# Splitting one subtraction, moving two, and loading the next tokens later in an attention and feed-forward kernel

## The diff under test

The low part of the gated hidden operand was one subtraction over four blocks. It becomes one over three blocks, in the old place, and one over the last block, which, while gate and value units alternate, stands behind the C22 of the next gate unit. C11 waits for the three-block part alone, and the write of C21 for the last block. The low part of the projection's first piece moves behind the last value unit, directly ahead of its C22, and the second piece's moves behind its C21. The load of the next group's tokens stands one unit later in SyncE's order, and so behind the first two pieces of the first expert.

```diff
@@ c11: what it waits for
             elif kind(n) == "gate":
-                dve.wait_ge(h_lo, gv)
+                dve.wait_ge(h_lo3, gv)
             elif n % UNITS == 2 * GUNITS:
-                dve.wait_ge(h_lo, gv)
+                dve.wait_ge(h_lo3, gv)
@@ gated_21
             dve.wait_ge(g21_ok, gv + 1)
+            if gv % GUNITS:
+                dve.wait_ge(h_lo, gv)
             nc.vector.tensor_tensor(cb[:, 3, :], bank(n, "a"), gate[:, 3, :], ALU.mult).then_inc(v21_ok, 1)
 
-        def hidden_lo(n):
+        def hidden_lo(n, blocks, ok):
             gv, up = pair_of(n)
             dve.wait_ge(h_hi, gv + 1)
-            nc.vector.tensor_tensor(hl[:, gv % GUNITS, :, :], cb[:, :, :], hh[:, gv % GUNITS, :, :].bitcast(F32),
-                                    ALU.subtract).then_inc(h_lo, 1)
+            nc.vector.tensor_tensor(hl[:, gv % GUNITS, blocks, :], cb[:, blocks, :],
+                                    hh[:, gv % GUNITS, blocks, :].bitcast(F32), ALU.subtract).then_inc(ok, 1)
+
+        def hidden_lo_123(n):
+
+            hidden_lo(n, slice(0, 3), h_lo3)
+
+        def hidden_lo_4(n):
+            hidden_lo(n, slice(3, 4), h_lo)
@@ dve_unit
             if before:
                 c22(n - 1)
+                if kind(n - 1) == "gate" and n % UNITS >= 2:
+                    hidden_lo_4(n - 2)
                 if kind(n - 1) == "val":
                     gated_rest(n - 1)
...
             if before and kind(n - 1) == "val":
-                hidden_lo(n - 1)
+                hidden_lo_123(n - 1)
             c11(n)
             c12(n)
@@ SyncE, over the units j of a group
-                    if j == 2 * GUNITS + 1 and s + 1 < SUPERS:
+                    if j == 2 * GUNITS + 2 and s + 1 < SUPERS:
                         sp.wait_ge(x_lo, XSPLITS * (2 * s + 1))
                         load_xb(sp, s + 1)
@@ VectorE, from the last value unit to the projection
                     dve_unit(n0 + j)
-                    if j >= 2 * GUNITS - 2:
-                        lo_piece(c0 + j - 2 * GUNITS + 2)
+                lo_piece(c0)
                 c22(n0 + 2 * GUNITS - 1)
                 gated_rest(n0 + 2 * GUNITS - 1)
                 gated_21(n0 + 2 * GUNITS - 1)
-                hidden_lo(n0 + 2 * GUNITS - 1)
+                lo_piece(c0 + 1)
+                hidden_lo_123(n0 + 2 * GUNITS - 1)
+                hidden_lo_4(n0 + 2 * GUNITS - 1)
```

More of the change, by code:

```diff
@@ L495, in build @@
         g21_ok, grest_ok = sem("g21_ok"), sem("grest_ok")
-        v21_ok, h_hi, h_lo = sem("v21_ok"), sem("h_hi"), sem("h_lo")
+        v21_ok, h_hi, h_lo3, h_lo = sem("v21_ok"), sem("h_hi"), sem("h_lo3"), sem("h_lo")
         r21_hi, r21_lo, rr_hi, rr_lo = sem("r21_hi"), sem("r21_lo"), sem("rr_hi"), sem("rr_lo")
```

## The computation

```
attn:  B, H, S, D = 4, 8, 576, 64; scores masked by 64x64 blocks (block_i >= block_j), softmax, times v
x   :  attention output as 2304 x 512
moe :  x = (sigmoid(x @ w_gate) * (x @ w_val)) @ w_out          # 512 -> 1536 -> 512
moe2:  p = domain_probs / (domain_probs.sum(-1) + 1e-9)         # 4 experts
       out = sum over e of p[:, e] * (relu(x @ w1[e]) @ w2[e])  # 512 -> 1024 -> 512
```

## Baseline

| what | value |
|---|---|
| median of three runs | 1460.06 us (1457.68 to 1461.47) |
| the profiled execution's own time | 1460.69 us |
| its span | 1458.9 us |
| PE busy | 1412.2 us (97%) |
| PEld busy | 1285.4 us (88%) |
| DVE busy | 899.9 us (62%) |
| ACT busy | 727.1 us (50%) |
| POOL busy | 432.2 us (30%) |
| chain that ended last | PE 84%, DVE 8%, SyncE's queue 3%, DMA 2% |

### Profiler output for the unedited kernel

One profiled execution on the slowest core, in us unless ns is written; L12 is line 12 of the kernel. 1 busy time (PEld: TensorE's weight loads), 2 busy tenths in 40 slices (PEclk: granted clock), 3 DMA queues, 4 the chain that ended last, 5 costly groups with the idle time before them and its releaser, 6 DMA issues.

```text
span 1458.9 us, 22264 instructions
## 1 busy us (share of the span) xinstructions
PE 1412.2 (97%) x7816; PEld 1285.4 (88%) x7816; DVE 899.9 (62%) x1551; ACT 727.1 (50%) x1472; POOL 432.2 (30%) x675
## 2 busy tenths in 40 slices
PE   5998998999999999999999999999999999999999
PEld 4877777899998989899999989899899999899897
DVE  4887889677545546376774636364757646364453
ACT  4777888656444324254663535253546436243341
POOL 3555667544201212021541112021234312022100
PEclk8999999999999999999999999999999999999999
DMA  7787887122214122132232222131232312131302
GB/s 167 187 205 179 212 217 183 50 81 77 83 32 143 58 73 73 44 97 77 73 89 86 87 73 73 44 102 44 73 97 63 101 58 73 44 102 44 101 8 80
DMA packets 201198, 136.76 MB, mean 94 GB/s; under 512 B 66144, under 2 KB 170624, under 8 KB 201088
## 3 DMA queue, kind: packets, MB, share of 16 engines
q1 hardware_dynamic: 199504, 134.42, 33.2%
q10 hardware_dynamic: 1520, 0.89, 0.3%
q0 software_dynamic: 64, 0.04, 0.0%
HBM read 97.55 MB, written 9.44 MB: 73 GB/s over the span
## 4 chain that ended last, share of the span: by engine, by line
PE 84%; DVE 8%; SPq 3%; DMA 2%; issue 1%; ACT 1%; POOL 1%; DVEq 0%; ACTq 0%; POOLq 0%
PE pb L929 26%; PE pb L931 25%; PE pb L930 25%; DVE ptl L335 2%; PE pt L400 2%; SPq L146 2%; DVE nmax L313 2%; PE ov L425 1%; PE st L388 1%; PE st L436 1%; SPq L138 1%; PE st L389 1%; DVE x1p L348 1%; DMA craw<-in_moe_w_dram 1%; DVE qtl L341 1%
## 5 line engine op out<-in xcount | busy, mean ns | idle before, releaser
L929 PE MATMUL pb<-xch,ul 128*128 128x384 f32 x1176 | 398.7, 339 | 5.2 <-DVE cb L863 3.7
L931 PE MATMUL pb<-xch,uh 128*128 128x384 f32 x1176 | 393.6, 335 | 0.0
L930 PE MATMUL pb<-xcl,uh 128*128 128x384 f32 x1176 | 393.3, 334 | 0.0
L720 POOL TENSOR_TENSOR us<-ura 128x256 f32<-128x256 f32 x84 | 62.3, 742 | 850.7 <-DVE ul L664 832.6
L929 PEld LDWEIGHTS pb<-xch,ul 128*128 128x128 f32 x1176 | 220.7, 188 | 23.1 <-issue 16.1
L931 PE MATMUL pb<-ch,rh 128*128 128x512 f32 x576 | 224.6, 390 | 0.0
L930 PE MATMUL pb<-cl,rh 128*128 128x512 f32 x576 | 224.5, 390 | 0.0
L929 PE MATMUL pb<-ch,rl 128*128 128x512 f32 x576 | 224.1, 389 | 0.0
L930 PEld LDWEIGHTS pb<-xcl,uh 128*128 128x128 f32 x1176 | 220.9, 188 | 0.4
L931 PEld LDWEIGHTS pb<-xch,uh 128*128 128x128 f32 x1176 | 220.7, 188 | 0.0
L832 DVE TENSOR_TENSOR cl<-craw,ch 128x512 fp32r<-128x512 f32 x132 | 91.5, 707 | 113.8 <-ACT ch L767 113.6
(11 more groups left out here) (104 smaller groups left out, 2553.6 us busy)
## 6 DMA issues: line engine op xcount, KB each, us to landing
ura<-in_moe_w_dram SPq DMA_DIRECT2D x96, 256.0 KB, 3.1
craw<-in_moe_w_dram SPq DMA_DIRECT2D x96, 256.0 KB, 2.8
ura<-in_moe_w_gate_dram SPq DMA_DIRECT2D x36, 256.0 KB, 3.3
ura<-in_moe_w_val_dram SPq DMA_DIRECT2D x36, 256.0 KB, 3.3
craw<-in_moe_w_out_dram SPq DMA_DIRECT2D x36, 256.0 KB, 3.2
qhl<-qth SPq DMA_DIRECT2D x32, 144.0 KB, 3.2
qhl<-qtl SPq DMA_DIRECT2D x32, 144.0 KB, 3.1
qlh<-qtl SPq DMA_DIRECT2D x32, 144.0 KB, 3.1
```

The lines of the kernel that those rows point to most:

```text
L720: nc.gpsimd.tensor_tensor(us[:, 0, :], a21, a22, ALU.add).then_inc(us_ok, 1)
L929: nc.tensor.matmul(acc, lhs[1], rhs[0], start=start, stop=False, skip_group_check=True)
L930: nc.tensor.matmul(acc, lhs[0], rhs[1], start=False, stop=False, skip_group_check=True)
L931: return nc.tensor.matmul(acc, lhs[0], rhs[0], start=False, stop=stop, skip_group_check=True)
```

## Timing with the edit

The edit hardly moved the run time (-0.39%).

The changed kernel takes 1454.84 us (median of six runs, 1453.01 to 1456.03) against 1460.58 us for the kernel before (six runs, 1457.48 to 1461.89). The ratio is 0.9961, with a 95% interval of 0.9947 to 0.9975: 5.7 us less, where 2.3 us were forecast.

A forecast was written before the change was run, and what follows sets the result against it. It took TensorE, busy 97% of the span, as the bound where the change acts: 1460.1 less 2.0 (token load) less 0.8 (split) gives 1457.3, set to 1457.8 us as some may come back, between 1454.8 and 1461.0.

The forecast's parts named there:

- the two causes named: First and second groups' waits for C22 behind the token load, about 2 us; split low part in gate units, 0.8 us.
- Only those 3.7 us can be taken away: Gate, value and expert units: of 5.2 us idle ahead of first matmuls, only 3.7 us waiting for C22 can be saved.
- The term for the split: Gate units: a quarter of a 1.76 us subtraction goes from ahead of C11, C12 and C22; counted as 0.8 us gained.
- 1.6 us remainder: What is left of the 3.7 us of C22 waits for the split to take; half was counted, 0.8 us.
- the 0.4 us per gate unit: Time that splitting the low part removes ahead of C11, C12 and C22 on VectorE, some 0.4 us per gate unit.
- The token load: First expert: one unit later, its piece loads first; waits of 1.5 us (first group) and 0.6 us (second) saved, about 2 us.
- The chain that the prediction read: First expert: token load delays a piece to 9.46 us, then ScalarE's rounding, VectorE's low part, C22 at 448.60, TensorE released 449.30.
- The guess of 0.6 us in the second group: Second group: the estimated wait that the later token load would save, 0.6 us.
- The projection's pieces: Projection start: second piece's low part, now behind C21 at about 769.0 to 769.7, in time by under 1 us; counted nothing.
- The way to the other side: Each group: second piece's low part or weights behind the token load too late, 2 us three times, 1463 us; slower chance 0.06.

## Looking back

### Why the prediction was right about the direction and too low on the size

The forecast was 1457.8 us with a range from 1454.8 to 1461.0, and 0.85 for a time within 0.3% of before. The measured 1454.84 us is 0.39% below the time before, so the outcome was the one that had been given 0.09, though the interval (0.25% to 0.53% less) does not shut out a gain below 0.3%. That the time fell inside the range was luck: it lies 0.04 us above the lower edge, and the same kernel, measured again on another chip, took 1453.71 us against 1460.05 us before. The direction and the two causes named were right; one term of the sum was too small by a factor of nearly six, and another, taken as nothing, was a loss.

**The main cause.** The split of the hidden operand's low part is what made the kernel faster: with the split alone the kernel took 1456.1 us (ratio 0.9964), and it shortened the three gate and value stages by 1.4, 1.6 and 1.6 us. C22 is the read-out on VectorE for which TensorE's block product p4 has to wait. VectorE ran without a pause from that subtraction (2.08 us) over C11 and C12 to C22, C22 ended too late in every gate unit but the first, and the weight loads of p4 stood still for it, 0.3 us in four of them and 0.9 us in the last, where the low part of a projection piece stood ahead of C22 as well. With a quarter of the subtraction behind C22 the one ahead is 1.68 us, and the 0.3 us gaps close. That it is the place and not the smaller or earlier work was shown by exchanging C22 and the last block's subtraction in the changed kernel: the same instructions took 1460.15 us (ratio 0.9995), with all five gaps of a group back at 0.4 us.

**The step that failed: "Only those 3.7 us can be taken away".** The prediction took the idle time ahead of the matmuls, 5.2 us with 3.7 us of it for C22, for all that TensorE lost in the units. The same trace had 23.1 us of idle time ahead of the weight loads of the same products, 16.1 of it under "issue". After the change all waits of the weight loads behind attention added up to 15.8 us, against 21.1 before: 5.3 us less, against a measured 5.7 us (7.8 us of "issue" gone, 2.2 us of a new wait come). The matmuls' row counts a part of the stalls as work: in the second group's gate and value stage the same 500 matmuls were busy 89.0 us before and 88.0 us after, while the weight loads were busy 86.1 and 86.2 us. The stall shows where a weight load starts late: 0.53 us instead of 0.17 us after its neighbour. The Trainium skill, page "Perfetto Trace Analysis", section "Identifying the Most-Contended Engine", says to judge how close TensorE is to its limit by MFU (the matmul FLOPs done as a share of the peak) and the busy share of LDWEIGHTS, and not by that of the matmuls. The trace agrees: matmuls were busy 97% of the span and weight loads 88%, and the missing microseconds were found in the idle time of the weight loads.

**The term for the split.** It was counted as half of a 1.6 us remainder, 0.8 us. With the split alone it measured 4.6 us by the stages (5.3 us by the ratio, 3.5 to 6.9). The prediction had the 0.4 us per gate unit right; it then capped it by the matmuls' wait instead of multiplying it. Fifteen gate units with 0.3 us each make 4.5 us.

**The token load.** The next group's tokens are now loaded behind the first two pieces of the first expert's weights. Forecast 2.0 us. With the later load alone the kernel took 1457.8 us, which is 1.9 us less by its ratio of 0.9987 (0.7 to 3.2 us by the interval), and 1.6 us by its stage, the first expert's units of the first group. The chain that the prediction read was the right one. The guess of 0.6 us in the second group was wrong for the kernel before, where that expert took 28.5 us with either load. The late piece comes there at other timings: with the split alone, the units of the first expert took 29.4 us in both groups.

**The projection's pieces.** The low parts of the projection's first two pieces of weights now stand behind the last value unit. This was counted as nothing, with the second piece named as the risk. The second piece was in time: its low part ended at 766.13 us, some 0.6 us before it was used, and the projection's stage is no longer than before. It was the first piece that came too late: its low part now ran behind C11 and C12 of the last value unit, and the weight loads of the projection waited 0.7 us for it in each group. With the move alone the gap that it removed and this wait were equal, 0.6 us each, and nothing changed (1461.4 us, ratio 1.0006). Beside the split only 0.5 us of gap was left to remove, so there it costs 0.2 to 0.3 us in each group by the stages, and the kernel without it took 1452.84 us against 1453.71. With the first piece put into VectorE's idle time ahead of C11 the wait was gone, and the kernel took 1452.48 us.

**The sum with the measured terms.** By the stages, 4.6 us for the split, less 0.8 us for the pieces' move, and 1.5 us for the token load make the 5.3 us that the stages of the changed kernel show.

**The way to the other side** (weights or the second piece too late, 2 us three times) did not come. The queue had room for the moved token load: the first experts took 28.6 us in both groups.

### What to carry to other kernels

When TensorE seems full, count the late starts of its weight loads by unit and look at what the engine that releases them did just before, in the order of its program; 0.3 us in each of fifteen units is worth more than the one 1.5 us wait that heads the list. In the engine that releases TensorE, put every instruction that nobody awaits yet behind the one that is awaited, splitting it if only a part fits: here such moves, two splits and the later token load, with hardly any change in the amount of work, took 1460 us to 1443.5 us. Check each moved instruction's own reader too: the first piece, moved to save a gap, made a wait of its own.

### What the runs showed that was not expected

The profile can leave a wait for VectorE without a name: the gap that closes when C22 is moved is filed under "issue" at the weight load, with 0.11 us from C22's end to the load's start, and from 300 us on only four appear, in the kernel before, as waits of a matmul for C22 (L863), one of 0.6 us in each group's gate and value stage and one of 1.5 us in the first expert.

A gap of the weight loads is not worth the same everywhere: in the units, with loads 0.17 us apart, five gaps of 1.4 us in all, in which the loads waited for a copy by ScalarE, gave back 1.2 to 1.3 us per stage when ScalarE's rounding ahead of that copy was split; in the experts 0.6 us of shown idle time was worth 0.4 us.

The start of the steady stage after attention varied from 291.1 to 296.4 us over eleven kernels in which attention was left untouched, for a reason that no run here shows. Profiled spans alone would have ranked some of them wrongly (1457.1 us with the split alone, 1455.9 us with the later load alone, where the medians are 1456.1 and 1457.8), while the same stage in two kernels agreed within about 0.1 us.
